# Issuing the two accumulated halves of each attention score tile in two successive steps

### What does this kernel compute?

```python
mask = q_bucket[:, :, :, None] == k_bucket[:, :, None, :]
scores = scale * np.matmul(q, k.transpose(0, 1, 3, 2))
scores = np.where(mask, scores, -1000000000.0)
scores = scores - np.max(scores, axis=-1, keepdims=True)
attn = np.exp(scores)
attn = attn / (np.sum(attn, axis=-1, keepdims=True) + 1e-09)
attn_out = np.matmul(attn, v)              # 2 x 8 heads, 768 x 768, head size 64
...
x = ...                                    # heads side by side: 2 x 768 x 512
k = np.maximum(xk @ w_k, 0.0)              # xk, xr: x mixed with the row before it
x = 1.0 / (1.0 + np.exp(-(xr @ w_r))) * (k * k @ w_v)
u = x + (x.transpose(0, 2, 1) @ U @ V).transpose(0, 2, 1)
return u + np.maximum(u @ w_ch1, 0.0) @ w_ch2
```

### What does the change do?

The function that issued a score tile is cut in two. The first (high by high) is issued at the end of the even step, with the wait for the slot; the second in the odd step, where the whole tile stood, with the wait for the masks. What is computed stays the same, and each slot still gets its four matmuls in the same order.

```diff
-            def score_tile(p, n):
+            def score_high(p, n):
...
-                rows = slice(P * t, P * t + P)
-                for qs, ks, start in (((QHL, KHH, True)), ((QHB, KLB, False))):
-                    if t == 0 and not start:
-                        if first:
-                            pe.wait_ge(first_masks, 2 * h + 2)
-                        else:
-                            pe.wait_ge(masks_moved[h], MASKS * (p + n // NQ))
-                    for c0, c1 in ((0, BANK), (BANK, S)):
-                        last = mm(dst[:, c0:c1], qk[h][:, qs, rows], qk[h][:, ks, c0:c1], start, not start)
+                for c0, c1 in ((0, BANK), (BANK, S)):
+                    mm(dst[:, c0:c1], qk[h][:, QHL, P * t:P * t + P], qk[h][:, KHH, c0:c1], True, False)
+
+            def score_low(p, n):
+
+                h, t = n % NQ // 6, n % 6
+                dst = score[n % 2]
+                if t == 0:
+                    if isinstance(p, int) and p == 0 and n < NQ:
+                        pe.wait_ge(first_masks, 2 * h + 2)
+                    else:
+                        pe.wait_ge(masks_moved[h], MASKS * (p + n // NQ))
+                for c0, c1 in ((0, BANK), (BANK, S)):
+                    last = mm(dst[:, c0:c1], qk[h][:, QHB, P * t:P * t + P], qk[h][:, KLB, c0:c1], False, True)
                 last.then_inc(s_ready, 1)
+
+            def score_tile(p, n):
+                score_high(p, n)
+                score_low(p, n)
...
                     n = 3 * u + SCORES_AHEAD + kt // 2
-                    scored = kt % 2 == 1 and not (end and n >= 0)
+                    scored = not (end and n >= 0)
                     if scored and kt == LAG:
-                        score_tile(p, n)
+                        score_low(p, n)
                     if not (first and m < LAG):
                         values(p, m - LAG)
-                    if scored and kt != LAG:
-                        score_tile(p, n)
+                    if scored and kt % 2 == 0:
+                        score_high(p, n)
+                    elif scored and kt != LAG:
+                        score_low(p, n)
```

### Where does the old version spend its time?

How to read it: one execution, slowest core, us unless ns; L and a number is a source line. 1 busy time by engine, 2 the same in 40 slices (tenths; PEclk the granted TensorE clock), 3 DMA queues, 4 the chain that set the end, 5 groups by cost and what they waited for, 6 DMA issues and landing times.

```text
span 720.6 us, 12443 instructions
## 1 busy us (share of the span) xinstructions
PE 706.6 (98%) x3908; PEld 632.0 (88%) x3908; DVE 385.8 (54%) x692; ACT 335.0 (46%) x737; POOL 202.7 (28%) x252
## 2 busy tenths in 40 slices
PE   7999999999999999999999999999999999999998
PEld 6889898898988889888888889888999998989887
DVE  5998898988989876574636654122311131122112
ACT  4798888979888962342423454131111111111110
POOL 2636474654746773000000363162000000000000
PEclk9999999999999999999999999999999999999999
DMA  8676857667675101000020142031200020001001
GB/s 182 151 170 148 203 128 184 156 141 182 138 169 126 34 1 33 1 2 5 0 64 1 45 137 89 30 116 45 88 1 0 1 87 0 0 0 45 1 0 45
DMA packets 59521, 53.10 MB, mean 74 GB/s; under 512 B 33888, under 2 KB 48736, under 8 KB 58528
## 3 DMA queue, kind: packets, MB, share of 16 engines
q1 hardware_dynamic: 57920, 52.29, 28.8%
q10 hardware_dynamic: 1568, 0.39, 0.3%
HBM read 23.57 MB, written 3.15 MB: 37 GB/s over the span
## 4 chain that ended last, share of the span: by engine, by line
PE 86%; DMA 4%; DVE 4%; ACT 2%; issue 2%; POOL 1%; SPq 1%; ACTq 0%; POOLq 0%; DVEq 0%
PE psum L713 77%; PE psum L729 7%; DMA chunks<-chunks 4%; DVE chunks L1285 1%; DVE row_min L1329 1%; PE psum L944 1%; DVE chunks L1293 1%; PE psum L805 1%; SPq L368 1%; DMA x<-in_q_dram 1%; ACT chunks L1085 1%; ACT o_main L1072 1%; ACT x L1119 0%; ACT chunks L1072 0%; DVE res L1556 0%
## 5 line engine op out<-in xcount | busy, mean ns | idle before, releaser
L713 PE MATMUL psum<-chunks 128*128 128x512 f32 (+2 forms) x1200 | 254.7, 360 | 1.8 <-ACT x L1119 1.7
L713 PEld LDWEIGHTS psum<-chunks 128*128 128x128 f32 x1200 | 210.1, 188 | 26.0 <-ACT x L1119 2.4
L1538 DVE SCALAR_TENSOR_TENSOR al<-psum,ah 128x384 fp32r<-128x384 f32 x64 | 35.7, 557 | 201.2 <-ACT ah L1263 201.2
L713 PE MATMUL psum<-uTh,chunks 128*128 128x384 f32 x512 | 141.6, 339 | 0.0
L1285 DVE TENSOR_TENSOR chunks<-psum,chunks 128x384 fp32r<-128x384 f32 x242 | 127.6, 546 | 19.4 <-ACT chunks L1072 17.2
L1263 ACT ACTIVATE ah<-psum 128x384 fp32r<-128x384 f32 x64 | 31.5, 492 | 221.4 <-PE psum L713 221.4
L713 PE MATMUL psum<-chunks,ah 128*128 128x512 f32 x384 | 121.9, 399 | 0.0
L522 POOL TENSOR_TENSOR chunks<-raw,chunks 128x512 f32 (+4 forms) x48 | 68.2, 1446 | 169.8 <-ACT chunks L1072 168.5
L713 PE MATMUL psum<-chunks,v_split 128*128 128x384 f32 x384 | 111.4, 372 | 2.5 <-ACT o_main L1072 0.9
L729 PE MATMUL psum<-ident,x 128*128 128x128 f32 x660 | 106.7, 275 | 3.6 <-DVE chunks L1285 2.8
L729 PEld LDWEIGHTS psum<-ident,x 128*128 128x128 f32 x660 | 81.0, 141 | 18.7 <-DVE chunks L1285 6.9
(11 more groups left out here) (89 smaller groups left out, 588.8 us busy)
## 6 DMA issues: line engine op xcount, KB each, us to landing
chunks<-chunks SPq DMA_DIRECT2D x15, 576.0 KB, 4.7
raw<-in_moe_w_ch_dram SPq DMA_DIRECT2D x32, 256.0 KB, 2.8
chunks<-chunks SPq DMA_DIRECT2D x15, 384.0 KB, 6.6
vn<-in_v_dram SPq DMA_DIRECT2D x16, 192.0 KB, 3.9
out_dram<-res SPq DMA_DIRECT2D x12, 256.0 KB, 2.1
chunks<-chunks SPq DMA_DIRECT2D x15, 192.0 KB, 6.7
x<-in_q_dram SPq DMA_DIRECT2D x14, 192.0 KB, 2.9
chunks<-in_bucket SPq DMA_DIRECT2D x14, 192.0 KB, 3.8
```

The lines of the kernel that those rows point to most:

```text
L713: return nc.tensor.matmul(dst, a, b, start=start, stop=stop)
L1538: nc.vector.scalar_tensor_tensor(out=al[:, f % 2, :], in0=bank(f % 2, HALF), scalar=0.0, in1=ah[:, f % 2, :].bitcast(F32), op0=ALU.max, op ...
```

### How fast was the old version?

| | |
|---|---|
| time, median of 3 runs | 723.66 us (722.76 to 723.84) |
| profiled execution | 722.4 us, span 720.6 us |
| TensorE matmul busy | 706.6 us (98%) |
| TensorE weight load busy | 632.0 us (88%) |
| VectorE busy | 385.8 us (54%) |
| ScalarE busy | 335.0 us (46%) |
| GpSimd busy | 202.7 us (28%) |

### What was expected?

TensorE was taken to bound the attention rounds. Plain pairs 19 us and bucket products 2 us, less 4 us of idle time and 3 us in the last round, made 14 us more: 737.5 us, range 725 to 747.

### What happened to the run time?

Run time went up by 2.9%.

The kernel takes 743.64 us (median; 743.54 to 744.98) against 723.22 us before: 20.4 us more, ratio 1.0288, 95% interval 1.0274 to 1.0303. The mean granted TensorE clock is 0.999 of full speed in the trace before and 1.000 in the one after, so nothing of this is clock.

A forecast was written before the change was run, and what follows sets the result against it.

The forecast's parts named there:

- The bound: Attention rounds: TensorE bounds the kernel, busy 39.50 of 40 us, so only about 0.5 us per 40 to win.
- The loop: From first half through transposes, copy and exponential back to the next first half: 2.52 us per pair, against 2.07 before.
- The 0.13: In the predicted circle, the release after the exponential, before the first half: about 0.13 us.
- Plain pairs: Pairs of steps without extra work: each loses about 0.45 us; 43 pairs, 19 us.
- bucket products: Products that now stand inside the predicted circle of waits: an estimated 2 us more.
- The credits: Two amounts taken off the predicted loss: about 4 us of TensorE idle time and 3 us in the last round.
- The 4 us: VectorE and ScalarE catch up during the waits, so TensorE's present idle time, about 4 us over 290, goes.
- The 3 us: The last round may already be slower than a plain pair, so 3 us less is lost.
- what the prediction called little: Loss of pairs with preparation or bit products, whose extra work lies in the shadow of the predicted circle; no size given.
- The other side: Second half ends sooner in the odd step, exponential moves forward, wait vanishes: 720 us; chance of faster 0.12.

### Why was the prediction right, and which of its terms were off?

**Main cause.** The change made the kernel 20.4 us slower (723.22 to 743.64 us) because it puts the wait for a score slot (one of the two PSUM buffers for score tiles), and two score products, ahead of the odd step's transposes of probabilities on TensorE, which works in order. The exponential that frees the slot, the two products, the transposes, ScalarE's copy of them and the next exponential then form a loop of 2.41 us, where the two steps took 2.07 us before, with TensorE's matmuls busy for 39.50 of 40 us. That is shown from both sides: with the same split, but the first half behind the transposes, the kernel took 723.5 us against 722.76 before; with the wait alone ahead of them, and no product, 732.61 us; with the whole tile ahead of them, unsplit, 767.02 us. So about half of the cost comes with the wait for the slot ahead of the transposes, and the rest with the products between the two.

**The bound, right.** The prediction said that TensorE bounds the attention rounds and has only about 0.5 us in 40 to give. No kernel here was faster than the one before, and with the loop TensorE went from 263 matmuls in a 40 us stretch to 242.

**The loop, right in kind, a little too long.** It was put at 2.52 us from rows of the kernel before; it measured 2.41. In the trace after, the first half starts 0.05 us behind the end of the exponential's sum, not 0.13, and transposes to copy take 0.65 us, not 0.70. The 0.13 was not the time from a release to a start: before the change the score tile's loads began when the transposes' loads ended (162.85 and 0.42, 163.27), so TensorE's own order set it.

**Plain pairs, about right.** The prediction charged 0.45 us for each of 43 pairs of steps without extra work, 19 us, and 2 us for bucket products. A round is a pair of heads, and its share for the six middle ones of the eight rounds was 30 times 0.45 and 2, 15.5 us. By the starts of exponentials, four plain pairs in a row went from 7.83 to 9.76 us, and the group with the bucket products and the fifth plain pair from 7.46 to 7.97: six times 1.93 and 0.51 make 14.6 us. That the loop is shorter than forecast (2.41, not 2.52) did not show in the sum, because the start was lower too: before, the exponentials of the four pairs were only 1.96 us apart (7.83 over 4), less than the 2.07 of TensorE's pair, and after 2.44 (9.76 over 4), so each lost 0.48 us. That the two differences cancel is luck.

**The credits: one wrong, one nearly right.** The prediction took 7 us off its sum: 4 because the engines would catch up during the waits, so that TensorE's idle time would go, and 3 because the last round might already be slower than a plain pair. The 4 us are the mis-sized term: nothing of them came. In place of less idle time there was more: the idle time before TensorE's largest group of weight loads rose from 26.0 to 50.9 us. The 3 us were nearly right: before the change the exponentials of the last round were already 2.33 us apart on average, and it lost 3.3 us where 2.4 (12 times 0.45, less 3) were left for it. The other term put too low is what the prediction called little: the five pairs of a middle round that carry preparation (transposes of q and k for the next pair of heads) or products for its sign bits lost 0.40 us a round, 2.4 us in six. The first round lost 1.1 us in place of 0.45; there the split with its wait behind the transposes lost 1.0 too and the wait alone 0.1, so that this part may not be the loop's. So 14 us were forecast and 20.4 measured. Without the two credits the prediction's own terms give 21, which is partly luck, since the last round's credit was mostly earned and pairs that were to lose little make up for it.

**Why pairs with long extra work lose too.** With the wait alone moved, these five pairs lost 0.43 us a round, as much as with the change (0.40), so at that size the loss comes with the wait and not with the two products behind it; with the whole tile behind the wait they lost 1.01. That TensorE can no longer run ahead over the wait when work is uneven would explain it, and also why the wait alone cost 9.9 us with a loop no longer than the two steps took before; no run isolates that, and it stays open.

**The other side did not come.** A second half that ends sooner was said to be the best chance for a faster kernel, if it moved the exponential forward. It doesn't: in the trace after, ScalarE starts the exponential right behind its copy (0.37 us after the copy's start), and the copy waits for the transposes, 35.7 us in all against 10.1.

### What carries over to other kernels?

Before moving a wait earlier on an engine that works in order, list what stands behind it and follow each item until it comes back to the wait; the sum of that circle is the shortest period the loop can have, however little each engine is busy. Splitting the accumulation cost next to nothing here (at most 0.2%) while its wait stayed behind the work that the other engine needs next. A circle that is just as long as the busiest engine's work need not be free either: here moving the wait alone made one of 2.08 us against 2.07, and cost 9.9 us of 723.

### What did the runs show of the hardware?

In these traces TensorE's weight loads did not pass a weight load that was waiting. The odd step's transposes read the same probability tiles as the even step's before them, and VectorE had done reading the bank that they write at 176.63 (its subtraction of the transposes at 174.55 ran from 176.08 for 0.55 us), so nothing of theirs was missing, and still their loads started at 178.47, 0.34 us behind the first half's loads, which waited until 178.13. The Trainium skill (TensorE: Matmul & The Clock Gate, section "Architectural detail: the array is 16× 32×32, not 1× 128×128") says that this queue can pull weight loads ahead of matmuls in flight; these rows show no such step over a load that waits for a semaphore.

The exponential with a row sum is two instructions in the trace, 0.91 us and then 0.20 us for reading the sum. In the trace after, the slot's next product started only behind the second (177.88 and 0.20, then 178.13). The exponential before it ran from 177.09 to 178.00, so reading the sum, which begins before that end, makes the loop 0.08 us longer.
